# Second-layer logits as VectorE multiply-and-sum passes, and a re-spaced merged loop, in a two-layer mixture-of-experts kernel

## The diff under test

First layer: TensorE no longer transposes y nor multiplies it by w_gate2, and ScalarE no longer copies the transpose. w_gate2 is loaded transposed and broadcast to all partitions, and VectorE makes one scalar_tensor_tensor pass with a sum for each of the eight experts: five right after y is scaled, three in the next step, after the low parts of the hidden rows.
Merged loop: the 28 pieces of a phase are laid out anew, with the last four hidden pieces of an expert at the head of the next phase and two pieces at each of the twelve points of the search. The list of rows, the transposes of the rows and the low parts of the weights move to other digits. Half of slot_hot is made by GpSimd. An owner number per row takes the place of the one-hot tensors of ownership, and some operations on the digits are merged or made once ahead of the loop.

```diff
-DOWNS = 12
-LIST_AT, TURN_AT = 1, 2
-LOWS_AT = [[], [0, 1], [2, 3], [4], [5], [6], [7], []]
-PRE = 3
-SEGS = [3, 3, 3, 2, 2, 2, 2, 2, 1, 2, 2, 1]
+HEAD = 4
+SOON = 5
+DOWNS = HEAD + 12
+LIST_AT, TURN_AT = 3, 5
+LOWS_AT = [[], [], [0], [1], [2], [3], [], [4]]
+SEGS = [2] * 12
 KSEARCH = 16
...
+        wg2 = sf("wg2", [P, E, DM])
...
+            sp.dma_start(wg2[:, :, :], bass.AP(w_gate2.tensor, 0, [[0, P], [DM, E], [1, DM]])).then_inc(gate_loaded, 16)
...
             def scatter(st, i):
-                pool.wait_ge(y_done[st] if st else l2_out, val(i + 1))
+                if not isinstance(i, int) or i > 0:
+                    pool.wait_ge(scattered[st], val(16 * i))
                 chain(g.tensor_copy(sidx[:, :], idx[:, bass.ds(val(i), 1)]))
+                pool.wait_ge(l2_out, val(E * (i + 1)))
                 pool.sem_inc(waited[0], 1)
                 dst, w = ((y_d, YW), (out, DM))[st]
...
+            def pick_late(r):
+                pool.wait_ge(places_ready, r + 1)
+                if r:
+                    pool.wait_ge(listed, r)
+                for j in range(TC // 2, TC):
+                    last = g.tensor_scalar(slot_hot[:, j, :], iota_l[:, :], mlo[:, j:j + 1], None, ALU.is_equal)
+                last.then_inc(late_picks, 1)
+
             for ph in range(1, E + 2):
                 q, r = ph - 2, ph - 1
+                if r < E:
+                    pick_late(r)
                 if q >= 0:
                     store_second(q, 0)
                 if r < E:
...
-            def transpose_y(i):
-                pe.wait_ge(y_done[0], val(i + 1))
-                pe.wait_ge(yt_out, val(i))
-                for c in range(KC):
-                    last = tr(bank[6][:, P * c:P * c + P], y[:, P * c:P * c + P], ident[:, :])
-                last.then_inc(yT_done, 1)
-
-            def second_logits(i):
-                pe.wait_ge(yt_out, val(i + 1))
-                pe.wait_ge(l2_out, val(i))
-                for c in range(KC):
-                    last = mm(bank[7][:, 0:E], yt[:, c, :], wg2[:, c, :], start=c == 0, stop=c == KC - 1)
-                last.then_inc(l2_done, 1)
-
...
-            def step1(i, cur=True, prev=True, prev2=True):
+            def step1(i, cur=True, prev=True):
                 if cur:
                     g, par = group_of(i)
                     up(0, i, g, par, 0)
-                if prev2:
-                    transpose_y(i - 2)
                 if prev:
                     transpose_h(0, i - 1)
                 if cur:
                     up(0, i, g, par, 1)
-                if prev2:
-                    second_logits(i - 2)
                 if cur:
                     transpose_x(0, i + 1)
                 if prev:
...
+                pe.wait_ge(late_picks, r + 1)
...
             def outward(q, t, part):
                 if part == 0:
-                    if t == 0:
-                        pe.wait_ge(low_done, (W1U + W2U) * (q + 1))
                     if GT * q + t >= 2:
                         pe.wait_ge(out_copied, GT * q + t - 1)
                 if t == 0:
+                    pe.wait_ge(low_done, (W1U + W2U) * q + W1U + part + 1)
                     pe.wait_ge(hlow_done, FC * q + 2 * part + 2)
...
+                    elif q >= 0 and k >= HEAD:
+                        outward(q, (k - HEAD) // 4, k % 4)
                     elif q >= 0:
-                        outward(q, k // 4, k % 4)
+                        hidden(q, FC - HEAD // 2 + k // 2, k % 2)
...
-                segments(1)
+                segments(HEAD // 2)
                 if 0 <= r < E:
                     rank_mine(r)
-                segments(PRE - 1)
+                segments(HEAD // 2)
                 for t in range(STEPS):
                     if t == LIST_AT and 0 <= r < E:
                         list_mine(r)
                     if ph < PH:
                         any_full(ph, t)
                     if t == TURN_AT and 0 <= r < E:
+                        turn_rows(r, 1)
+                    segments(SEGS[t] - 1)
+                    if t == TURN_AT - 1 and 0 <= r < E:
                         turn_rows(r, 0)
-                        segments(1)
-                        turn_rows(r, 1)
-                        segments(1)
+                    if t == TURN_AT and 0 <= r < E:
                         turn_rows(r, 2)
-                    else:
-                        segments(SEGS[t] - 1)
                 if ph < PH:
...
-            def step(st, i, cur=True, nxt=True, prev=True, prev2=True):
-                if prev2:
-                    act.wait_ge(yT_done, val(i - 1))
-                    act.wait_ge(l2_done, val(i - 2))
-                    copy(yt[:, :, :].rearrange("p c t -> p (c t)"), bank[6][:, :]).then_inc(yt_out, 1)
+            def step(st, i, cur=True, nxt=True, prev=True):
...
+            def second_logits(i, experts):
+                if 0 in experts:
+                    dve.wait_ge(y_done[0], val(i + 1))
+                for e in experts:
+                    if e >= 2:
+                        dve.wait_ge(l2_out, val(E * i + (e - 1)))
+                    elif not isinstance(i, int) or i > 0:
+                        dve.wait_ge(l2_out, val(E * i + (e - 1)))
+                    stt(bank[6 + e % 2][:, :], y[:, 0:DM], 1.0, wg2[:, e, :], ALU.mult, ALU.mult, accum_out=y[:, DM + e:DM + e + 1]).then_inc(l2_out, 1)
+
             def step(st, i, cur=True, nxt=True, prev=True, prev2=True):
                 if prev:
                     h_lo(st, i - 1)
                 if prev2:
-                    dve.wait_ge(l2_done, val(i - 1))
-                    vec.tensor_copy(y[:, DM:YW], bank[7][:, 0:E]).then_inc(l2_out, 1)
+                    second_logits(i - 2, range(SOON, E))
                 if cur and nxt:
...
+                if prev:
+                    second_logits(i - 1, range(SOON))
...
-            step(0, tiles + 1, cur=False, prev=False)
+            second_logits(tiles - 1, range(SOON, E))
...
-                first_expert(chain, eq3[:, :, :], eq3[:, :, :], ix[:, :], TC, iota_e8[:, :, :], iota_e[:, :, :], cf[:, :, :])
-                chain(tt(cb[:, :, :], cf[:, :, :], free[:, :].unsqueeze(2).to_broadcast([P, TC, E]), ALU.mult))
+
+            def prepare_rest(ph):
+                chain(stt(eq3[:, :, :], eq3[:, :, :], -8.0, iota_e8[:, :, :], ALU.mult, ALU.add))
+                chain(red(ix[:, :], eq3[:, :, :], AXX, ALU.min))
+                chain(tt(ix[:, :], ix[:, :], gone[:, :], ALU.add))
+                chain(tt(cb[:, :, :], iota_e[:, :, :], ix[:, :].unsqueeze(2).to_broadcast([P, TC, E]), ALU.is_equal))
...
                 chain(ts(shutting[:, :], iota_e[:, 0, :], m1[:, 0:1], None, ALU.is_equal))
-
-                chain(tt(cf[:, :, :], cb[:, :, :], b8(shutting[:, :], TC), ALU.mult))
-                chain(red(tk[:, :], cf[:, :, :], AXX, ALU.add))
-                tt(tied[:, :], tk[:, :], eqt[:, :], ALU.mult).then_inc(tied_ready, 1)
...
-                tt(cf[:, :, :], cb[:, :, :], tk[:, :].unsqueeze(2).to_broadcast([P, TC, E]), ALU.mult)
-                tt(free[:, :], free[:, :], tk[:, :], ALU.subtract)
+                stt(given[:, :], ix[:, :], 1.0, tk[:, :], ALU.add, ALU.mult)
+                stt(gone[:, :], tk[:, :], 2.0 * E, gone[:, :], ALU.mult, ALU.add)
                 ts(shut8[:, :], shutting[:, :], -BIG, None, ALU.mult)
                 chain(tt(open8[:, :], open8[:, :], shutting[:, :], ALU.subtract))
-                chain(tt(oh[:, :, :], oh[:, :, :], cf[:, :, :].rearrange("p j e -> p e j"), ALU.add))
+                chain(tt(owner[:, :], owner[:, :], given[:, :], ALU.add))
+                if 0 < ph < E + 1:
+                    weight_lows(ph - 1, [W1U + W2U - 1])
+                    lows_until(DOWNS + 8)
                 dve.wait_ge(taken, ph + 1)
...
-                chain(tt(mine_of[:, :, :], oh[:, :, :], (shutting if r < PH else open8)[:, :].unsqueeze(2).to_broadcast([P, E, TC]), ALU.mult))
-                chain(red(mine[:, :], mine_of[:, :, :].rearrange("p e j -> p j e"), AXX, ALU.add))
-                if r == PH:
-                    chain(tt(mine[:, :], mine[:, :], free[:, :], ALU.add))
-                vec.tensor_copy(mineb[:, :], mine[:, :]).then_inc(mine_ready, 1)
-                chain(ts(other[:, :], mine[:, :], -1.0, 2.0 * CAP, ALU.add, ALU.mult))
+                if r < PH:
+                    vec.tensor_scalar(mineb[:, :], owner[:, :], m1[:, 0:1], None, ALU.is_equal).then_inc(mine_ready, 1)
...
-                tt(slot_hot[:, :, :], iota_l[:, :].unsqueeze(1).to_broadcast([P, TC, P]), mlo[:, :].unsqueeze(2).to_broadcast([P, TC, P]), ALU.is_equal
-                   ).then_inc(picks_ready, 1)
+
+            def pick_early(r):
+                half = TC // 2
+                dve.wait_ge(places_ready, r + 1)
+                tt(slot_hot[:, 0:half, :], iota_l[:, :].unsqueeze(1).to_broadcast([P, half, P]), mlo[:, 0:half].unsqueeze(2).to_broadcast([P, half, P]),
+                   ALU.is_equal).then_inc(picks_ready, 1)
 
```

(99 more changed lines are left out.)

19 lines of the change are left out of this document (7 added, 12 removed).

## The program it belongs to

```python
# attention over 4 x 8 heads x 768 x 64 -> x, 3072 x 512
# layer 1
logits = x @ w_gate + modality_bias[modality_id]
e_idx = np.argmax(logits, axis=1)
...
out[mask] = gate_w[mask, None] * (np.maximum(x[mask] @ w1[e], 0.0) @ w2[e])
# layer 2, x is layer 1's output
cap = N // E
logits = x @ w_gate
order = np.argsort(-logits.flatten())
for idx in order:
    tok, e = (int(idx) // E, int(idx) % E)
    if assigned[tok] >= 0 or counts[e] >= cap:
        continue
    assigned[tok] = e
    counts[e] += 1
...
out[mask] = np.maximum(x[mask] @ w1[e], 0.0) @ w2[e]
```

## Baseline

| what | value |
|---|---|
| time, median of 3 (lowest to highest) | 1100.49 us (1099.84 to 1103.88) |
| the profiled execution's own time, and its span | 1108.83 us, 1106.7 us |
| busy, share of the span | PE 85%, PEld 70%, DVE 53%, ACT 29%, POOL 20% |
| chain that ended last | PE 65%, DVE 20%, issue 7% |
| 0 to 286 us (attention, routing) | PE busy 224.59, DVE 179.92, PEclk 0.89 |
| 286 to 620 us (first layer) | PE busy 328.29, DVE 78.24, PEclk 0.99 |
| 620 to 690 us (first search) | PE busy 19.55, DVE 45.91, PEclk 0.52 |
| 690 to 1107 us (merged loop) | PE busy 367.38, DVE 280.65, PEclk 0.95 |

### One profiled run, no edit

One profiled execution on the slowest core, in us unless ns is written; L12 is line 12 of the kernel. 1 busy time (PEld: TensorE's weight loads), 2 busy tenths in 40 slices (PEclk: granted clock), 3 DMA queues, 4 the chain that ended last, 5 costly groups with the idle time before them and its releaser, 6 DMA issues.

```text
span 1106.7 us, 22036 instructions
## 1 busy us (share of the span) xinstructions
PE 939.8 (85%) x7642; PEld 772.7 (70%) x7643; DVE 584.7 (53%) x1683; ACT 320.9 (29%) x651; POOL 217.8 (20%) x294
## 2 busy tenths in 40 slices
PE   5899999816999999999998433989898989898995
PEld 4787878704788888888887322868676767676984
DVE  5756666577222222222221377777777777776650
ACT  3454444406122222222222003132222222224330
POOL 5633433001111111111111001020202020202011
PEclk9999999857999999999999655899899989999998
DMA  9667583704011111111110113141405050507210
GB/s 192 134 133 147 132 166 76 205 24 171 30 38 38 38 38 38 38 38 38 38 38 29 24 52 130 48 154 46 166 23 189 16 195 11 200 12 283 89 48 29
DMA packets 46014, 97.85 MB, mean 88 GB/s; under 512 B 7248, under 2 KB 19584, under 8 KB 45952
## 3 DMA queue, kind: packets, MB, share of 16 engines
q1 hardware_dynamic: 27200, 59.55, 18.5%
q0 software_dynamic: 8064, 26.46, 7.5%
q10 hardware_dynamic: 10688, 11.01, 4.7%
HBM read 77.49 MB, written 19.51 MB: 88 GB/s over the span
## 4 chain that ended last, share of the span: by engine, by line
PE 65%; DVE 20%; issue 7%; ACT 2%; DMA 2%; POOL 2%; DVEq 0%; ACTq 0%; SPq 0%; POOLq 0%
PE bank L766 25%; PE bank L905 9%; PE bank L920 8%; PE bank L678 4%; PE bank L659 3%; DVE w_low L1635 3%; PE bank L719 2%; PE bank L696 2%; PE bank L790 2%; PE bank L668 2%; DVE slot_hot L1614 2%; PE bank L813 2%; PE bank L928 1%; DVE ge L1511 1%; PE bank L856 1%
## 5 line engine op out<-in xcount | busy, mean ns | idle before, releaser
L905 PE MATMUL bank<-xh,w_high 128*128 128x384 f32 x256 | 96.7, 378 | 7.2 <-DVE xl L1639 7.2
L626 POOL DMA_INDIRECT out<-y_second,idx x24 | 35.4, 1475 | 316.2 <-ACT y_second L1049 313.3
L766 PE MATMUL bank<-w_high,xh 128*128 x200 | 82.8, 414 | 10.5 <-DVE gates L1398 10.5
L766 PE MATMUL bank<-w_high,hh 128*128 x200 | 83.1, 416 | 8.7 <-DVE hl L1405 8.7
L905 PE MATMUL bank<-xh,w_low 128*128 128x384 f32 x256 | 87.6, 342 | 0.0
L905 PE MATMUL bank<-xl,w_high 128*128 128x384 f32 x256 | 87.4, 342 | 0.0
L1049 ACT ACTIVATE w_high<-w_landed 128x1024 fp32r<-128x1024 f32 x64 | 63.9, 1049 | 72.1 <-DMA w_landed<-in_moe_w 72.1
L920 PE MATMUL bank<-w_high,hh 128*128 128x512 f32 x192 | 83.7, 436 | 0.0
L766 PE MATMUL bank<-w_low,hh 128*128 x200 | 80.7, 404 | 0.0
L766 PE MATMUL bank<-w_high,hl 128*128 x200 | 80.5, 402 | 0.0
L766 PE MATMUL bank<-w_low,xh 128*128 x200 | 80.2, 401 | 0.0
(11 more groups left out here) (288 smaller groups left out, 1962.3 us busy)
## 6 DMA issues: line engine op xcount, KB each, us to landing
w_landed<-in_moe_w SPq DMA_DIRECT2D x16, 2048.0 KB, 11.3
va<-in_v_win SPq DMA_DIRECT2D x16, 585.0 KB, 6.0
raw_w<-in_moe_w SPq DMA_DIRECT2D x4, 2048.0 KB, 11.9
k_raw<-in_k SPq DMA_DIRECT2D x16, 384.0 KB, 8.8
q_eye<-in_q ACTq DMA_DIRECT2D x16, 384.0 KB, 7.1
x_rows<-x ACTq DMA_DIRECT2D x12, 384.0 KB, 9.8
x_rows<-x SPq DMA_DIRECT2D x4, 387.0 KB, 7.5
xg<-x_rows,gidx POOLq DMA_INDIRECT x26, 3.4
```

Source lines behind the costliest of these rows:

```text
L626: pool.indirect_dma_start(out=out[:, :], out_offset=bass.IndirectOffsetOnAxis(ap=idx2[:, col:col + 1], axis=0), in_=y2[t][:, :], in_offset ...
L766: last = mm(ps, lhs[a][:, c, :], rhs[b](c), start=c == 0 and t == 0, stop=c == n - 1 and t == 2)
L905: last = mm(bank[fc % 2][:, 0:CAP], w[:, q % 2, c, f], a[:, c, :], start=c == 0 and t == 0, stop=c == KC - 1 and t == 2)
```

## Forecast, written ahead of the run

The prediction took TensorE to bound the first layer and VectorE's chain the merged loop's first search, where TensorE waits. Its sum, 1100.5 - 36 + 2 - 13 = about 1053, was given as 1055 us, range 1043 to 1071.

## Timing with the edit

The kernel now needs 2.8% less time.

The changed kernel took 1072.87 us (median of four, 1066.68 to 1075.05) where the kernel before took 1102.18 us beside it: a ratio of 0.9718, 95% interval 0.9688 to 0.9748, so 31 us faster. Measured a second time, it took 1068.84 against 1103.32 us, ratio 0.9681 (0.9644 to 0.9718), 35 us. The gains are worked out from the ratios; the difference of two medians can lie 2 us beside them. The forecast was 1055 us, 45 us faster.

What follows compares the result with a forecast made beforehand.

Steps and rivals of the forecast that it cites:

- The mechanism of the first layer: First layer: TensorE is the limit, tiles every 13.78 us, so transposes of y and logit matmuls taken off it shorten tiles.
- The merged loop's term: Merged loop: TensorE's work stays, only its waits shrink, 1.7 us for each of eight experts, 13 us.
- three reasons given for it: Merged loop: slot one-hots on VectorE halved (3.26 us), ownership tensors dropped, weight lows and pieces spread evenly.
- TensorE's work on the logits: First layer: transposes of y (0.60 us) and logit matmuls (0.95 us), less overlap 1.45 us per tile, 25 tiles: 36 us.
- The sums on VectorE: First layer: eight passes of 0.62 us, five and three fitting two gaps, cost nothing but some 2 us after the last tile.
- The strongest way to the other side: First layer passes over 1 us overrun the gap, adding 47 us; late GpSimd one-hots lose 10 us: 1112 us; slower 0.03.

## Looking back

### Why the prediction was wrong

The forecast was 45 us faster, and 31 to 35 were measured. The mechanism of the first layer was right: TensorE is its limit, and work taken off it shortens every tile. Its size was wrong, and that was most of the miss. The merged loop's term was too large as well, and two of the three reasons given for it were wrong.

**TensorE's work on the logits, put at 1.45 us per tile for 25 tiles, 36 us.** This was the step that failed. The size came from adding the busy times of the transposes (0.60 us) and of the logit matmuls (0.95 us), less a tenth for overlap. Busy times of pipelined matmuls run past the start of what follows. The distances of starts in the same timeline, 0.44 us from the transposes of y to those of the hidden rows and 0.81 us from the logit matmuls to the transposes of x, make 1.25 us. With the work off and the sums well placed a tile was 1.28 us shorter (12.50 against 13.78 us); with the work done twice it was 1.34 us longer. Of this the change kept 1.18 us (12.60 against 13.78 us). The forecast multiplied by 25 tiles, but the kernel has 23 distances between tiles ahead of the last one: 27 us, not 36.

**The sums on VectorE, said to be free but for 2 us after the last tile.** The size of a pass was right (0.65 us from start to start, 0.62 forecast), and so were the 2 us at the end (2.4 us more from the last y to the first count). Two small costs were not foreseen. Five sums ahead of the low hidden rows overfill their gap and hold the second product back by 0.1 us per tile. And ahead of the last tile VectorE runs through the empty rounds of its loop, 4 us of them, which it now begins 3.3 us of sums later, so that TensorE waited 8.5 us there instead of 3.7. The distance itself grew less, from 15.9 to 18.0 us: the work on the logits is gone there too, and from its first matmul to the scaling of y the second product behind the wait took 7.7 us instead of 8.8, since it ran fewer of its matmuls at the lower clock (0.63 us each, against 0.40). In all the first layer gave 27 - 2 - 2 = 23 us by the traces, and with this part of the change alone the kernel took 1078.3 us, a gain of 27 us (23 to 31), where the forecast had 34.

**The merged loop, put at 13 us by 1.7 us for each of eight experts.** With this part of the change alone the kernel gained 10 us (6 to 14). The forecast started from 32.2 us of TensorE's waits for the full marks and thought part of them in the first search; all of them lie in the six phases behind it that have a search, so that the last two experts had none to give. These waits did fall to 9.5 us, but TensorE then waited for the next things in the chain, the comparisons and the low parts of the hidden layer, and all its waits together fell only from 52.6 to 44.0 us.
The forecast gave three reasons, halved one-hots, dropped ownership tensors and even spacing, and as a gain of the whole only the second held. With the operations of VectorE merged and dropped and all else placed as before, the loop from its first count to the end took 458.1 us, like the changed kernel's 457.9 and 459.5, against 466.6 with the old operations; in phases 1 to 6 VectorE was busy 240 us instead of 258 and TensorE waited 42.0 us instead of 53.4, at a granted clock that was no higher (0.93 and 0.94).
The new places alone shortened the six phases by 6.4 us and lengthened what follows the last search by 3.8 us. They took no waits away (48.4 against 42.0 us); pieces moved out of these phases, since the last hidden pieces of an expert are put off to the next phase. The halved one-hots were worth nothing on the whole: all on VectorE the kernel took 1068.7 us, with half on GpSimd 1068.8 us. They saved 3 to 5 us beside a search and cost 7 us after the last one. GpSimd needs 9.2 us for 12 of them (0.766 us each); TensorE waited 2.9 us for them there, and its same matmuls were busy 99.4 instead of 95.0 us at a lower granted clock (0.93 against 0.96).

**The strongest way to the other side, passes over 1 us that overrun the gap,** didn't come about: a pass took 0.65 us, and five just fill the gap. What it feared of an overrun was real, though: with all eight sums ahead of the low rows the kernel took 1132.8 us, 64 more than the changed one.

**What the traces of one pair hide.** The two profiled executions lie 42 us apart, close to the forecast, and would have seemed to bear it out. Some 8 us of that is granted clock in the merged loop: the same code of the loop took 338.4 us at a mean of 0.91, twice, and 330.6 us at 0.94. The change in the first layer isn't needed for the better clock: with the transposes and logits done twice and none of the new sums, the old loop took 331.8 us at 0.93. And the kernel before itself went from 1094.65 us at a mean granted clock of 0.932 over the whole span to 1108.96 us at 0.922 in eleven executions. So the same code falls to the lower level more or less often, and why one execution or another does stays open. That the first layer's part measured 27 us where its stages explain 23 is within the interval.

So the cause of the measured gain is, first, that TensorE no longer does the transposes of y and the second layer's logits, which made a tile of the first layer 1.18 us shorter, 23 to 27 us in all; and second, fewer chained VectorE operations in the merged loop, 8.5 us by one trace of each kernel and 7 us by their medians (1078.3 and 1071.2 us), whose intervals overlap. The sum of the two, 30 to 36 us, is close to the 31 to 35 us measured.

### What to carry to other kernels

Price work taken off a pipelined engine by the distance between the starts of what stands ahead of it and what stands behind it, not by its busy time. When an engine gets new work in a gap, lay out the ring that runs through it (here y, sums, low rows, second product): while the ring is shorter than the bottleneck's own step, the work is free; beyond that every pass counts in full. When a change is meant to remove one wait, add up all the waits of the bottleneck engine afterwards, since it may only wait for the next thing in the chain (here 23 us went from one wait, 9 us from all). Where a loop's last phases lack the work that hides the rest, look at them by themselves, since work put off to the next phase, or to a slower engine, is paid there.

### What the runs showed of the hardware

- VectorE took 1.72 us from the last instruction of a runtime loop's round to the first of the next. With five queued passes of 0.65 us each ahead of the turn, 0.30 us was left of it; with the same passes behind it tiles came every 13.75 us instead of 12.60.
- A wait of TensorE of 1.8 us per tile (1.9 at most) came with a granted clock of 0.91 in 8 of 17 stretches of 20 us, where it had been 1.00, and some tiles took 16.1 instead of 14.6 us: over all 24 distances a tile grew by 2.7 us (15.5 against 12.8), where the longer ring alone gives 1.96. A wait of 1.0 us per tile, in the kernel with the passes behind the turn, left the clock at 1.00.
- A one-hot of 128x128 took GpSimd 0.766 us, while VectorE made 24 of them in one instruction of 3.26 us.
